# Turning the activations of blocks 3 to 14 by VectorE and a pass through device memory

### Which function is being tuned?

```python
out = einsum('bshk,bskhg->bshg', softmax(weight_gen), windows_of_7(x))   # 8 heads of 24
h = out @ w_in                                                          # 192 -> 2048
P = a[0] + a[1]*h + a[2]*h**2 + a[3]*h**3
Q = 1 + abs(b[0])*abs(h) + abs(b[1])*h**2
x = (P / (Q + 1e-6)) @ w_out                                            # 2048 -> 192
xn = x / sqrt(mean(x*x) + 1e-6) * rms_g
g, val = xn @ w_gate, xn @ w_val                                        # 192 -> 1536
y = (g * sigmoid(g) * val) @ w2_out                                     # 1536 -> 192
```

### What was edited?

Blocks 0 to 2 and the last are turned as before. For blocks 3 to 14 VectorE transposes the 32x32 blocks of `flat` and of `xn_t` (one instruction of 128x768 each, `x_turn` and `xn_turn`), SyncE writes the outcome to device memory in 4 transfers, one for each group of 32 partitions, in runs of 512 bytes, and reads the columns back in 2. ScalarE and VectorE read them in SBUF, with one instruction for the last 64 features where there were two. TensorE's transposes of these blocks, and the PSUM banks that they took, fall away. The turned blocks and the columns lie in `stage` and `norm_rows`, which hold weights in the opening.

```diff
@@ -68,8 +68,8 @@
-glu 6 3, qy 1 1, newton 0 1, glu 7 3, newton 1 1, xn 0 2, horner 8 1, horner 9 1, horner 10 1, glu 8 3,
-glu 9 3, py 2 1, qy 2 1, glu 10 3, horner 11 1, newton 2 1, qy 3 1, glu 11 3,
+glu 6 3, qy 1 1, newton 0 1, glu 7 3, newton 1 1, xn 0 2, xn_turn 0 2, horner 8 1, horner 9 1, horner 10 1, glu 8 3,
+glu 9 3, py 2 1, qy 2 1, glu 10 3, x_turn 0 0, horner 11 1, newton 2 1, qy 3 1, glu 11 3,

...
+TURNED = 3
...
@@ -343,9 +346,35 @@
+        x_turned, x_moved = sem("x_turned"), sem("x_moved")
+        x_written, xn_written = sem("x_written"), sem("xn_written")
+        xn_turned, xn_moved = sem("xn_turned"), sem("xn_moved")
         stored = sem("stored")
+        def by_engines(blk):
+            return isinstance(blk, int) and (blk < TURNED or blk == LAST)
+        def flips(blk):
+            return 2 * min(blk, TURNED)
+        x_blocks, xn_blocks = stage[:, 0, 0:ROW], norm_rows[:, ROW:2 * ROW]
+        moved = stage[:, :, :].rearrange("p a f -> p (a f)")
+        x_cols_a, x_cols_b = moved[:, ROW:ROW + T], moved[0:DB, ROW + T:ROW + 2 * T]
+        xn_cols_a, xn_cols_b = moved[:, ROW + 2 * T:ROW + 3 * T], moved[0:DB, ROW + 3 * T:ROW + 4 * T]
+        SQ = 32
+        MOVES = 2
+        in_dram = [nc.dram_tensor(name, (D, T), F32, kind="Internal").ap() for name in ("x_turns", "xn_turns")]
+        def in_blocks(rows):
+            return rows.rearrange("p (j f a) -> p f j a", j=SLOTS, a=SQ)
+        def of_blocks(tile):
+            return tile.rearrange("p (f j a) -> p f j a", j=SLOTS, a=SQ)
...
@@ -506,13 +535,46 @@
                 sp.dma_start(out_rows[:, bass.ds(i * ROW - STORE_LAG * ROW, ROW)],
                              y_out[:, :, :].rearrange("p j d -> p (j d)")).then_inc(stored, 16)
 
+            def move(blk, blocks, cols_a, cols_b, which):
+                written, landed = ((x_written, x_moved), (xn_written, xn_moved))[which]
+                if not isinstance(blk, int) or blk > TURNED:
+                    sp.wait_ge(landed, (blk - TURNED) * (16 * MOVES))
+                for q in range(P // SQ):
+                    sp.dma_start(in_dram[which].rearrange("(f a) (q c) -> q a f c", a=SQ, c=P)[q],
+                                 blocks[q * SQ:(q + 1) * SQ, :].rearrange("a (f c) -> a f c", c=P)).then_inc(written, 16)
+                sp.wait_ge(written, (blk - (TURNED - 1)) * (16 * (P // SQ)))
+                sp.dma_start(cols_a, in_dram[which][0:DA, :]).then_inc(landed, 16)
+                sp.dma_start(cols_b, in_dram[which][DA:D, :]).then_inc(landed, 16)
+            def move_x(blk):
+                wait(sp, x_turned, blk - (TURNED - 1))
+                if not isinstance(blk, int) or blk > TURNED:
+                    sp.wait_ge(x_ready, blk * 2)
+                move(blk, x_blocks, x_cols_a, x_cols_b, 0)
+            def move_xn(blk):
+                wait(sp, xn_turned, blk - (TURNED - 1))
+                if not isinstance(blk, int) or blk > TURNED:
+                    sp.wait_ge(xn_ready, blk * 2)
+                move(blk, xn_blocks, xn_cols_a, xn_cols_b, 1)
             for i in range(STORE_LAG):
                 load(i)
-            with sp.Fori(STORE_LAG, LAST - 1) as i:
+            for i in range(STORE_LAG, TURNED + 1):
                 load(i)
+                move_x(i + 1)
                 store(i)
-            for i in range(LAST - 1, LAST + STORE_LAG):
+            with sp.Fori(TURNED + 1, LAST - 1) as i:
+                move_xn(i - 1)
+                load(i)
+                move_x(i + 1)
                 store(i)
+            move_xn(LAST - 2)
+            store(LAST - 1)
+            move_xn(LAST - 1)
+            store(LAST)
+            store(LAST + 1)
 
             sp.wait_ge(yo_last, 1)
             sp.dma_start(out_rows[:, LAST * ROW + ROW // 2:LAST * ROW + ROW],
...
@@ -647,7 +716,14 @@
 
             def x_high(blk, part):
                 wait(act, h_ready, blk * 16)
-                wait(act, xt_ready, blk * 2 + (part + 1))
+                if not by_engines(blk):
+                    wait(act, x_moved, (blk - (TURNED - 1)) * (16 * MOVES))
+                    if part == 0:
+                        act.activation(x_ah[:, :], x_cols_a, ACT.Copy).then_inc(xt_hi, 1)
+                    else:
+                        act.activation(x_b[0:DB, :], x_cols_b, ACT.Copy).then_inc(xt_hi, 1)
+                    return
+                wait(act, xt_ready, flips(blk) + (part + 1))
                 if part == 0:
                     act.activation(x_ah[:, :], x_bank(blk, 0), ACT.Copy).then_inc(xt_hi, 1)
                 else:
...
@@ -710,9 +786,16 @@
                 last.then_inc(ss_ready, 1)
 
             def xn_high(blk, part):
-                wait(act, xnt_ready, blk * 2 + (part + 1))
                 wait(act, g_ready, blk * 12)
                 wait(act, v_ready, blk * 12)
+                if not by_engines(blk):
+                    wait(act, xn_moved, (blk - (TURNED - 1)) * (16 * MOVES))
+                    if part == 0:
+                        act.activation(xn_ah[:, :], xn_cols_a, ACT.Copy, scale=G_A).then_inc(xn_hi, 1)
+                    else:
+                        act.activation(xn_b[0:DB, :], xn_cols_b, ACT.Copy, scale=G_B[0:DB]).then_inc(xn_hi, 1)
+                    return
+                wait(act, xnt_ready, flips(blk) + (part + 1))
                 if part == 0:
                     act.activation(xn_ah[:, :], bank[XNX_BANK[0]][:, :], ACT.Copy, scale=G_A).then_inc(xn_hi, 1)
                 else:
...
@@ -854,17 +943,48 @@
 
             def normalised(blk, _):
                 wait(dve, rms_ready, blk + 1)
-                wait(dve, xnt_ready, blk * 2)
+                if isinstance(blk, int) and blk <= TURNED:
+                    wait(dve, xnt_ready, blk * 2)
                 rows = dn1[:, :, 0:2 * D].rearrange("p b (j d) -> p b j d", d=D)
                 inverse = RMS_INV.rearrange("p (b j) -> p b j", b=2).unsqueeze(3)
+                if not by_engines(blk):
+                    dve.tensor_tensor(xn_t.rearrange("p (b j d) -> p b j d", b=2, d=D), rows,
+                                      inverse.broadcast_to([P, 2, 2, D]), ALU.mult).then_inc(xn_rows, 1)
+                    return
                 split = "p (b j) d -> p b j d"
                 dve.tensor_tensor(firsts(xn_t).rearrange(split, b=2), rows[:, :, :, 0:DA],
                                   inverse.broadcast_to([P, 2, 2, DA]), ALU.mult)
                 dve.tensor_tensor(lasts(xn_t).rearrange(split, b=2), rows[:, :, :, DA:D],
                                   inverse.broadcast_to([P, 2, 2, DB]), ALU.mult).then_inc(xn_rows, 1)
 
+            def xn_turn(blk, _):
+                if by_engines(blk):
+                    return
+                wait(dve, xn_rows, blk + 1)
+                if not isinstance(blk, int) or blk > TURNED:
+                    wait(dve, xn_moved, (blk - TURNED) * (16 * MOVES))
+                dve.transpose(of_blocks(xn_blocks), in_blocks(xn_t)).then_inc(xn_turned, 1)
+
+            def x_turn(blk, _):
+                if by_engines(blk):
+                    return
+                wait(dve, conv_ready, blk - 1)
+                if isinstance(blk, int) and blk == TURNED:
+                    dve.wait_ge(wlo, LOWS)
+                else:
+                    wait(dve, x_moved, (blk - TURNED) * (16 * MOVES))
+                dve.transpose(of_blocks(x_blocks), in_blocks(flat[:, :])).then_inc(x_turned, 1)
+
...
```

More of the change, by code:

```diff
@@ L102 @@
 down1 2 2, up1 12 2 < value 11 0, xnx 0 1 < gate 11 0, down1 3 2, down2 9 0, down1 4 2, xnx 1 1 < value 10 0,
-up1 13 2 < up1 11 2, down1 5 2, down2 10 0, up1 14 2 < xnx 0 1, xpose 0 3 < up1 12 2, up1 15 2 < xnx 1 1,
-down2 11 0, xpose 1 3 < up1 13 2, down1 6 2, gate 0 1 < up1 14 2, down1 7 2, gate 1 1 < up1 15 2,
-value 0 1 < xpose 0 3, gate 2 1 < xpose 1 3, gate 3 1 < gate 0 1,
+up1 13 2 < up1 11 2, down1 5 2, down2 10 0, up1 14 2 < xnx 0 1, up1 15 2 < xnx 1 1,
+down2 11 0, down1 6 2, gate 0 1 < up1 14 2, down1 7 2, gate 1 1 < up1 15 2,
+value 0 1 < up1 12 2, gate 2 1 < up1 13 2, gate 3 1 < gate 0 1,
 """)
@@ L138 @@
 horner 8 2, horner 9 2, newton 1 2, glu 8 0, glu 9 0, glu 10 0, horner 10 2, py 2 2, qy 2 2, newton 2 2,
-glu 11 0, horner 11 2, qy 3 2,
+glu 11 0, horner 11 2, qy 3 2, x_turn 0 3,
 """)
@@ L206, in run_iterations @@
         ops[name](blk, n)
-    iteration(OPENED)
-    with eng.Fori(OPENED + 1, last) as i:
+    for i in range(OPENED, TURNED + 3):
+        iteration(i)
+    with eng.Fori(TURNED + 3, last) as i:
         iteration(i)
@@ L618, in tap_add @@
                 else:
-                    wait(pool, xt_ready, blk * 2)
+                    if isinstance(blk, int) and blk <= TURNED:
+                        pool.wait_ge(xt_ready, blk * 2)
+                    else:
+                        wait(pool, x_turned, blk - TURNED)
                     done, rows = conv_heads, product.rearrange("p j (h g) -> p j h g", h=H)
[L621 to L624, removed]
+                    if by_engines(blk):
```

(36 more changed lines are left out.)

### Where does the old version spend its time?

How to read it: one execution, slowest core, us unless ns; L and a number is a source line. 1 busy time by engine, 2 the same in 40 slices (tenths; PEclk the granted TensorE clock), 3 DMA queues, 4 the chain that set the end, 5 groups by cost and what they waited for, 6 DMA issues and landing times.

```text
span 1397.9 us, 20754 instructions
## 1 busy us (share of the span) xinstructions
PE 1366.4 (98%) x7134; PEld 1230.5 (88%) x7134; DVE 1167.2 (83%) x1563; ACT 1083.6 (78%) x1487; POOL 393.2 (28%) x294
## 2 busy tenths in 40 slices
PE   7878999999999999999999999999999999999999
PEld 6867898898989989989899998989998999998988
DVE  8999979889888888889788888988889888888622
ACT  5987878887787977878897787888778797787521
POOL 3544152413233240423314133240423324000000
PEclk8999999999999999999999999999999999999999
DMA  8400000000100000000000100000000000000000
GB/s 215 110 0 33 1 32 13 32 12 1 43 1 31 11 31 11 0 31 11 31 11 0 43 0 31 11 31 11 0 31 11 31 11 1 12 1 0 12 12 12
DMA packets 13186, 32.40 MB, mean 23 GB/s; under 512 B 1630, under 2 KB 7644, under 8 KB 13144
## 3 DMA queue, kind: packets, MB, share of 16 engines
q1 hardware_dynamic: 12408, 31.65, 7.4%
q10 hardware_dynamic: 736, 0.20, 0.1%
HBM read 25.55 MB, written 6.29 MB: 23 GB/s over the span
## 4 chain that ended last, share of the span: by engine, by line
PE 91%; DVE 6%; ACT 1%; DMA 1%; issue 1%; SPq 0%; POOL 0%; POOLq 0%; ACTq 0%
PE dn L930 40%; PE bank L919 10%; PE bank L920 10%; PE bank L921 10%; PE bank L924 10%; PE bank L925 10%; PE bank L940 1%; DVE num L834 1%; DVE num L847 1%; DVE num L831 1%; DVE num L853 1%; DVE den L832 1%; DVE den L842 1%; DMA num<-in_moe_w_in_dram 1%; PE bank L943 0%
## 5 line engine op out<-in xcount | busy, mean ns | idle before, releaser
L930 PE MATMUL dn<-dn_w,num 128*128 128x192 f32 x2048 | 376.9, 329 | 7.8 <-DVE num L853 7.8
L930 PEld LDWEIGHTS dn<-dn_w,num 128*128 128x128 f32 x2048 | 342.8, 192 | 14.0 <-DVE num L853 8.7
L677 ACT ACTIVATE den<-bank,coef 128x512 f32<-128x512 f32 x256 | 175.7, 686 | 164.5 <-PE bank L925 155.7
L930 PE MATMUL dn<-dn_w,glu 128*128 128x192 f32 x1536 | 279.6, 326 | 0.0
L930 PEld LDWEIGHTS dn<-dn_w,glu 128*128 128x128 f32 x1536 | 255.1, 190 | 4.2
L831 DVE TENSOR_TENSOR num<-num,bank 128x512 f32<-128x512 f32 x256 | 175.0, 683 | 86.4 <-ACT num L679 85.0
L847 DVE SCALAR_TENSOR_TENSOR num<-num,coef,seed 128x1024 f32<-128x1024 f32 x128 | 165.6, 1294 | 49.5 <-ACT seed L700 49.1
L679 ACT ACTIVATE num<-bank,coef 128x512 f32<-128x512 f32 x256 | 199.8, 780 | 0.0
L882 DVE TENSOR_TENSOR glu<-glu,bank 128x512 f32<-128x512 f32 x192 | 131.1, 683 | 75.4 <-PE bank L925 73.7
L617 POOL TENSOR_TENSOR conv<-conv,prod 128x768 f32<-128x768 f32 x70 | 128.3, 1833 | 220.0 <-DVE den L842 101.3
L834 DVE SCALAR_TENSOR_TENSOR num<-num,coef,bank 128x512 f32<-128x512 f32 x256 | 190.1, 743 | 0.0
(11 more groups left out here) (152 smaller groups left out, 2010.7 us busy)
## 6 DMA issues: line engine op xcount, KB each, us to landing
x_in<-in_x_dram SPq DMA_DIRECT2D x14, 960.0 KB
out_dram<-y_out SPq DMA_DIRECT2D x15, 384.0 KB, 2.3
w_blk<-in_weight_gen_dram SPq DMA_DIRECT2D x14, 112.0 KB, 2.0
dn_w<-in_moe_w_out_dram SPq DMA_DIRECT2D x1, 1536.0 KB, 18.4
dn_w<-in_moe_w_out_dram SPq DMA_DIRECT2D x1, 1152.0 KB, 19.6
num<-in_moe_w_in_dram SPq DMA_DIRECT2D x2, 384.0 KB
num<-in_moe_w_in_dram SPq DMA_DIRECT2D x4, 192.0 KB
x_in<-in_x_dram SPq DMA_DIRECT2D x1, 768.0 KB
```

The source lines that it names most:

```text
L677: act.activation(chunk(den, c % 8), h, ACT.Abs, scale=B_RAW[:, 1:2])
L930: done = pe.matmul(banks[:, j // 2, j % 2 * D:(j % 2 + 1) * D], acts[:, j * P:(j + 1) * P], w, start=first and j % 2 == 0, stop=last, skip ...
```

### What were the times without the change?

| | |
|---|---|
| time, median of 3 | 1401.26 us (1400.17 to 1401.29) |
| span of the profiled execution | 1397.9 us (the profiled execution's only time) |
| TensorE matmuls | 1366.4 us busy, 98% of the span |
| TensorE in the chain that ended last | 91% of the span |
| VectorE, ScalarE, GpSimd busy | 83%, 78%, 28% |
| DMA | mean 23 GB/s; 6.29 MB written to device memory |
| TensorE waiting for another engine, longest entries | 12.3 us in 9 waits and 7.8 us in 3 waits, both for VectorE |

### What happened to the run time?

The edit saved 0.95% of the run time.

The changed kernel takes 1388.01 us (median of 4 runs, 1385.26 to 1390.75) against 1401.22 us before (1400.17 to 1401.29), a ratio of 0.9905 with an interval of 0.9893 to 0.9918: 13.2 us less. The profiled execution has a span of 1388.9 us.

A forecast was written before the change was run, and what follows sets the result against it. TensorE, busy for 98% of the span, was taken to bound the kernel. 1401.3 - 15.8 = 1385.5, plus about 1 us for block 3 and small delays, gave 1386.5 us, range 1382 to 1396.

The forecast's parts named there:

- 15.8 us: TensorE's chain, twelve blocks: two sets of six flips a block, 0.66 us each, 1.32 us a block, come off the path.
- 1 us for block 3 and small delays: End of the opening: block 3 is turned later than the others and may cost a few us once; about 1 us added.
- The additions are free: Beside the path: the two VectorE turns stand where it idles, 1.91 and 2.24 us; columns have some 7 us in hand.
- VectorE's turn of 128x768: VectorE, two turns a block: about 1 us each, estimated from its 128x1024 passes of 1.2 us.
- the turn, the write and the read back: Way through device memory: 6 to 9 us, shorter runs included, from 2.3 us for a 384 KB transfer.
- The rival in which the round trip takes some 20 us: Transfers queue singly; ScalarE and TensorE stand 3 us a block, ending near 1415 us; chance of slower 0.08.
- the twelve sets: Twelve blocks each lose flips of x and of the normalised rows, 0.66 us apiece, 1.32 us a block.
- the prediction's remark: ScalarE and VectorE read the last 64 columns in one instruction instead of two, giving some added time back; no size.
- a turn might get in GpSimd's way: A VectorE turn from SBUF may hinder GpSimd, which is busy only 28%; no size given.

### Why was the prediction right, and what it left out?

**The main cause is the flips' own time on TensorE.** TensorE was busy throughout the steady blocks and made up the chain that ended last. Twelve transposes of 128x128 a block stood in it, four taking 0.44 us and two 0.22, twice a block: 1.32 us. The prediction took that off for twelve blocks, 15.8 us, added 1 us for block 3 and small delays, and forecast 1386.5 us, with a range of 1382 to 1396. The kernel took 1388.0 us, 13.2 less than before. With the transposes put back into the changed kernel, though nothing reads them, and all the additions kept, the steady block went from 81.97 back to 83.15 us, as before, and the time to 1401.6 us (ratio to before 1.000, 0.999 to 1.001). The single instructions for the last 64 features and the operands in SBUF instead of PSUM bring nothing by themselves.

**The additions are free, as predicted.** VectorE's turn of 128x768 took 0.97 us (about 1 us was forecast), and each stands in a gap in which it had waited for ScalarE, 1.9 and 2.2 us long before and 0.85 and 1.3 us after. For x, the turn, the write and the read back take 7.9 us (6 to 9 were forecast), with 8.0 us to spare before ScalarE reads the columns. The Trainium skill, "DMA: Bandwidth & Descriptors", "Anatomy of one DMA", gives a transfer (measured there for ones issued from GpSimd) a fixed cost of about 2.0 us, to which the time of its bytes is added. SyncE's writes of 96 KB landed in 1.9 to 2.0 us in all, near that fixed cost. Two dependent rounds of transfers would be dear on the path; here nobody needs the columns for 15 us. The rival in which the round trip takes some 20 us and stalls ScalarE for 3 us a block did not come; its 1415 us is also not the sum of its terms, as 1401.3 - 15.8 + 12 x 3 is about 1421.

**What was mis-sized is the sum of 15.8 us: 0.13 us a block came back as a new wait.** The prediction put the additions beside the path, but did not ask what else ran beside TensorE in the stretch that it shortened. From the end of the matmuls of chunk 11 of the first layer, ScalarE reads the bank, VectorE does its polynomial and then the last gating product, and only then may TensorE write the bank of chunk 12. That chain is 6.3 us long before and after. TensorE's work in the same stretch fell by 0.66 us, past the 0.56 us that it had in hand over the product's end. The matmul now starts 0.06 us after the product ends, and the block is 0.13 us longer than it should be (from the rows it would be 0.66 - 0.56 + 0.06 = 0.16). With only the normalised rows moved, whose flips stood in this stretch, a block gains 0.53 us; with only the mixed rows moved, 0.66 us, all of it. With the product put one step ahead in VectorE's list, the changed kernel's block went from 81.97 to 81.83 us, the full 1.32 us under before, and the kernel took 1386.4 us; the same swap in the kernel before gave 83.15 us a block, no change. Over twelve blocks the wait is 1.6 to 1.7 us (from block 0 to block 14 the swap gave 1.72) of the 2.6 by which the gain missed 15.8.

**The flips of the mixed rows of block 3 gave nothing back.** The prediction counted them in the twelve sets, 0.66 us, and added about 1 us because block 3 is turned late. The late turn costs nothing that the rows show: VectorE's next idle time shrank by it, from 1.65 to 0.79 us. But those flips stood in the opening, and when they were gone TensorE waited 0.60 us at the next matmul for VectorE to read its bank. That matmul had nothing in hand: it starts 0.15 us after the end of the VectorE step in the kernel before (216.18 and 216.33) as in the changed one (220.74 and 220.89). The allowance of 1 us was thus near in size, by luck, for another reason than the one given. That is read from the rows of four executions; no run removed this wait.

**With these two waits the sum closes, and little is left for the scatter of the opening, the part before block 0's output is copied.** 15.8 - 0.7 for block 3 - 1.7 for the product is 13.4 us, which is what the changed kernel gained from block 0 to block 14 (1137.14 before, 1123.72 and 1123.82 in its two executions). With the product put ahead it gained 15.14 there, and 23 sets of 0.66 are 15.2. The medians show 13.2 us, and 13.0 when the kernel was run again.

A single execution can differ by more. In eight profiled executions of seven kernels, whose openings are all but the same, block 0 was copied between 214.05 and 219.49 us. In the slowest TensorE waited 6.1 us for GpSimd's low part of a weight piece, in the other execution of the same kernel 2.1 us; but with only the normalised rows moved it waited 6.1 us as well, with block 0 at 216.58, so that this wait alone is not the whole of it. In both of these executions the chain that ended last runs through a transfer of `x_in` (15.39 and 15.47 us long) and GpSimd's steps behind it, which started at 30.79 us in the slowest and at 28.09 us in the kernel before. That the opening differs by the landing of its loads is therefore likely, but it was not tried.

**VectorE got none of its time back**, against the prediction's remark. The two turns are 1.95 us, and its busy time rose by 2.3 us a block, 71.7 to 74.0. The single instructions save 0.22 us for the normalised rows' low part and 0.15 us for the rows themselves, but x's low part of 64x512 takes 0.95 us where two of 64x256 took 0.85, and one product of 128x1024 took 1.89 instead of 1.28 us. The prediction feared that a turn might get in GpSimd's way; GpSimd's busy time went from 25.0 to 25.4 us a block. None of it lay on the path.

### What carries over to other kernels?

When one engine is busy all the time and makes up the chain, work taken from it is gained even if the new way is long (here 7.9 us against 0.66), as long as the new way starts early enough and its instructions fall in gaps of the other engines. But every stretch of the busy engine has partners: before you take time out of it, note by how much each semaphore that it waits for is early (here 0.56 us in the steady block, and nothing at block 3), since a cut beyond that comes back as a wait. Such a wait can sometimes be moved away by a reordering that was worthless before, as here. With the opening scattered by 5 us, a difference of 1.5 us is read from the length of a steady block, which repeats to a few hundredths of a microsecond, and not from the total.

### What did the runs show of the hardware that was not expected?

A transpose of 128x128 in float32 shows 272 ns in its row, yet four in a row hold up the next matmuls by only 0.44 us, 0.11 us each, and their removal gave exactly that. The Trainium skill, "TensorE: Matmul & The Clock Gate", "Part 4: PE-mode transpose", gives about 275 ns for one inside a kernel (in bf16); the row agrees, but it is not what a stream of them costs.

One VectorE instruction of 64x512 with both inputs in SBUF and its output on the other 64 partitions took 0.95 us, while the 128x512 one beside it took 0.68 us with inputs in SBUF as well, and a scalar_tensor_tensor of 64x512 took 0.75. Why was not tried. A 128x1024 product (from 482.78 us) that overlapped a GpSimd product of 128x768 (482.05 to 483.59) took 1.89 us; the seven others of that block took 1.28 to 1.29 us. In all six steady blocks between 480 and 900 us it is so: the two overlap by 0.81 us where they overlapped by some 0.08 before, and the product takes 0.61 us more. That the overlap is the cause fits these numbers, but was not tried.
